# Dense K loaded with Q and spread on GpSimd into block-diagonal form, in a chunked attention + routed experts kernel

**Profile.** One profiled execution on the slowest core, in us unless ns is written; L12 is line 12 of the kernel. 1 busy time (PEld: TensorE's weight loads), 2 busy tenths in 40 slices (PEclk: granted clock), 3 DMA queues, 4 the chain that ended last, 5 costly groups with the idle time before them and its releaser, 6 DMA issues.

```text
span 1091.4 us, 16546 instructions
## 1 busy us (share of the span) xinstructions
PE 1005.6 (92%) x5930; PEld 823.9 (75%) x5931; DVE 460.2 (42%) x793; ACT 258.8 (24%) x407; POOL 182.1 (17%) x133
## 2 busy tenths in 40 slices
PE   5788935899999999997499999999999999999998
PEld 4677834788888888886388888888878888888886
DVE  6444663212212222211665454554545545455444
ACT  2223314122211221121122222222222222222221
POOL 3020240677100540000930100100100010000000
PEclk9878976999999999999699999999999999999999
DMA  9999955433411241110310110110001011001000
GB/s 213 235 263 292 293 197 190 178 131 132 160 44 46 84 149 48 38 48 22 113 39 1 39 39 1 39 40 1 12 28 39 1 39 39 1 1 39 1 1 38
DMA packets 30836, 90.41 MB, mean 83 GB/s; under 512 B 4928, under 2 KB 4928, under 8 KB 30784
## 3 DMA queue, kind: packets, MB, share of 16 engines
q1 hardware_dynamic: 15888, 46.61, 15.6%
q0 software_dynamic: 9216, 33.03, 8.9%
q10 hardware_dynamic: 5680, 10.01, 2.4%
HBM read 66.31 MB, written 23.33 MB: 82 GB/s over the span
## 4 chain that ended last, share of the span: by engine, by line
PE 50%; DVE 1%; DMA 0%; issue 0%; ACT 0%; POOL 0%; POOLq 0%
PE psA L1078 8%; PE psA L1079 8%; PE psR L1093 8%; PE psA L1080 8%; PE psR L1092 8%; PE psR L1094 8%; PE psG L1067 1%; DVE gx L1148 1%; DVE g L1173 0%; DMA gx<-ys,slot_all 0%; DVE gxl L1152 0%; POOL gx L1035 0%; DVE g L1170 0%; DVE g L1175 0%; DVE staging L1161 0%
## 5 line engine op out<-in xcount | busy, mean ns | idle before, releaser
L1078 PE MATMUL psA<-gxh,W 128*128 128x512 f32 x384 | 154.8, 403 | 4.4 <-DVE g L1175 2.9
L1080 PE MATMUL psA<-gxh,W 128*128 128x512 f32 x384 | 152.8, 398 | 0.9 <-issue 0.9
L1079 PE MATMUL psA<-gxl,W 128*128 128x512 f32 x384 | 153.3, 399 | 0.0
L1092 PE MATMUL psR<-W,gh 128*128 128x512 f32 x384 | 152.1, 396 | 0.0
L1093 PE MATMUL psR<-W,gh 128*128 128x512 f32 x384 | 152.0, 396 | 0.0
L1094 PE MATMUL psR<-W,gl 128*128 128x512 f32 x384 | 151.9, 396 | 0.0
L1129 ACT ACTIVATE g<-g 128x512 f32<-128x512 f32 x96 | 60.7, 632 | 293.3 <-DVE g L1170 293.3
L1170 DVE TENSOR_SCALAR g<-psA 128x512 f32<-128x512 f32 x96 | 66.3, 691 | 134.9 <-PE psA L1080 134.5
L814 PE MATMUL psH<-W,xh 128*128 x216 | 89.8, 416 | 7.0 <-DVE xl L923 3.5
L1177 DVE TENSOR_TENSOR gl<-g,gh 128x512 fp32r<-128x512 f32 x96 | 66.6, 694 | 67.0 <-ACT gh L1131 67.0
L885 ACT ACTIVATE h<-psH 128x512 f32<-128x512 f32 x54 | 32.3, 598 | 249.9 <-PE psH L816 249.9
(11 more groups left out here) (162 smaller groups left out, 1299.6 us busy)
## 6 DMA issues: line engine op xcount, KB each, us to landing
qk_in<-in_qk SPq DMA_DIRECT2D x48, 384.0 KB, 12.7
v_win<-in_v SPq DMA_DIRECT2D x48, 260.0 KB, 11.2
staging<-in_moe_w POOLq DMA_DIRECT2D x10, 1024.0 KB, 5.8
rows<-xs SPq DMA_DIRECT2D x28, 256.0 KB, 2.6
ys<-y ACTq DMA_DIRECT2D x26, 256.0 KB, 2.0
out<-staging SPq DMA_DIRECT2D x24, 256.0 KB, 2.0
staging<-in_moe_w_in POOLq DMA_DIRECT2D x4, 1024.0 KB, 6.2
staging<-in_moe_w_out POOLq DMA_DIRECT2D x4, 1024.0 KB, 5.8
```

The lines of the kernel that those rows point to most:

```text
L1078: nc.tensor.matmul(psA[f % 2][:, :], w_in_at(0, kk, f), xh[j][:, kk, :], start=(kk == 0), stop=False)
L1079: nc.tensor.matmul(psA[f % 2][:, :], w_in_at(0, kk, f), xl[j][:, kk, :], start=False, stop=False)
L1080: last = nc.tensor.matmul(psA[f % 2][:, :], w_in_at(1, kk, f), xh[j][:, kk, :], start=False, stop=(kk == KD - 1))
L1092: nc.tensor.matmul(psR[t][:, :], gh[f % 4][:, rows], w_out_at(0, f), start=(f == 0), stop=False)
```

**Starting point.**

| what | value |
|---|---|
| time, median of 3 runs | 1091.1 us (1086.04 to 1096.28) |
| profiled execution | 1093.02 us, span 1091.4 us |
| mean granted TensorE clock | 0.956 of full |
| TensorE busy, whole span | 1005.6 us (92%) |
| GpSimd busy, whole span | 182.1 us (17%) |
| score matmuls, first and last start | 7.4 and 135.7 us |
| matmul records up to 160 us | 1,956, or 81.5 for each of 24 tiles |
| GpSimd waiting for slots before it scatters | 116.8 us in 4 waits |

**Computes.**

```python
for c in range(nc):                       # 24 chunks of 32 tokens
    q_c = q[:, :, c_start:c_end]
    k_full = concat([mem_k, k[:, :, l_start:r_end]], axis=2)
    v_full = concat([mem_v, v[:, :, l_start:r_end]], axis=2)
    a = softmax(scale * q_c @ k_full.T)
    out[:, :, c_start:c_end] = a @ v_full
# x: (3072, 512)
logits = x @ w_gate + modality_bias[modality_id]
e_idx = argmax(logits); gate_w = softmax(logits)[e_idx]
moe = gate_w * (relu(x @ w1[e_idx]) @ w2[e_idx])       # 512 -> 1024 -> 512
out = elu(moe @ w_in) @ w_out                          # 512 -> 2048 -> 512
```

**Change tried.** The host no longer repeats the overlapping keys: for each head pair a tile has 160 key columns (128 tokens, 24 halo tokens, 8 memory keys) instead of 4 x 64 = 256, with both heads of a pair on their own 64 partitions, behind Q in one row of 1,152 floats (before: 1,536). One transfer over all 128 partitions brings it, in place of two over 64. GpSimd builds the block-diagonal windows in one of two buffers `k_diag`, by multiplying the dense K by a column of ones and zeros (`half`), two column blocks times (tokens, memory): four instructions a tile, 2,048 columns in all. GpSimd's scatters of a batch now stand between these instructions. V still comes as two transfers over 64 partitions; its rows in DRAM are padded from 1,040 to 1,152 floats, of which 1,040 are loaded. The zeros of all four V buffers are set by VectorE.

```diff
--- before.py
+++ after.py
@@ -55,8 +55,10 @@
 SCATTER_LAG = TPB + 5
 X_BUFS = 2 * TPB
 Q_COLS = PAIRS * P
-K_COLS = PAIRS * CPT * KEYS
+K_ROW = P + HALO + MEM
+K_COLS = PAIRS * K_ROW
 V_COLS = CPT * PAIRS * (HD + 1)
+V_PITCH = -(-V_COLS // 128) * 128
 
 
 class Chain:
@@ -127,7 +129,9 @@
             return ctx.enter_context(nc.semaphore(name))
 
 
-        qk_in = [sb(f"qk_in{j}", [P, K_COLS + Q_COLS + K_COLS]) for j in range(NBUF)]
+        qk_in = [sb(f"qk_in{j}", [P, Q_COLS + K_COLS]) for j in range(NBUF)]
+        k_diag = [sb(f"k_diag{j}", [P, 2, PAIRS, CPT, KEYS]) for j in range(2)]
+        half = sb("half", [P, 2])
         v_win = [sb(f"v_win{j}", [P, 2, V_COLS]) for j in range(NBUF)]
         shifted = [sb(f"shifted{j}", [P, HEADS, KEYS]) for j in range(2)]
         probs = [sb(f"probs{j}", [P, HEADS, KEYS]) for j in range(2)]
@@ -225,28 +229,25 @@
         slots_ready = sem("slots_ready")
         scattered = [sem(f"scattered{n}") for n in range(X_BUFS)]
         setup, warmed = sem("setup"), sem("warmed")
-        zeros_set = [sem(f"zeros_set{n}") for n in range(2)]
+        zeros_set, halves_ready, k_copied = sem("zeros_set"), sem("halves_ready"), sem("k_copied")
         counted, tables = sem("counted"), sem("tables")
         pads_ready, pads_written = sem("pads_ready"), sem("pads_written")
         ranks_known = sem("ranks_known")
         block = ctx.enter_context(nc.Block())
 
         def k_of(g, r, c):
-
-            whole = qk_in[g % NBUF][:, :]
-            return bass.AP(whole.tensor, whole.offset + KEYS * (CPT * r + c), [whole.ap[0], [K_COLS + Q_COLS, 2], [1, KEYS]])
+            return k_diag[g % 2][:, :, r, c, :]
 
         def q_of(g, r, c):
-            at = K_COLS + P * r + CHUNK * c
+            at = P * r + CHUNK * c
             return qk_in[g % NBUF][:, at:at + CHUNK]
 
         def v_of(g, r, c):
             at = (HD + 1) * (PAIRS * c + r)
             return v_win[g % NBUF][:, :, at:at + HD + 1]
 
-        def empty_halves(j):
-            return (qk_in[j][HD:P, 0:K_COLS], qk_in[j][0:HD, K_COLS + Q_COLS:2 * K_COLS + Q_COLS],
-                    v_win[j][HD:P, 0, :], v_win[j][0:HD, 1, :])
+        def empty_v(j):
+            return (v_win[j][HD:P, 0, :], v_win[j][0:HD, 1, :])
 
         @block.sync
         def _(sp):
@@ -254,12 +255,12 @@
                 j = g % NBUF
                 if g >= NBUF:
                     sp.wait_ge(scored, g - NBUF + 1)
-                sp.dma_start(qk_in[j][0:HD, 0:K_COLS + Q_COLS], qk[g, 0:HD]).then_inc(qk_loaded[j], 16)
-                sp.dma_start(qk_in[j][HD:P, K_COLS:2 * K_COLS + Q_COLS], qk[g, HD:P]).then_inc(qk_loaded[j], 16)
+                    sp.wait_ge(k_copied, 4 * (g - NBUF + 1))
+                sp.dma_start(qk_in[j][:, :], qk[g]).then_inc(qk_loaded[j], 16)
                 if g >= NBUF:
                     sp.wait_ge(summed, g - NBUF + 1)
-                sp.dma_start(v_win[j][0:HD, 0, :], v[g, 0:HD]).then_inc(v_loaded[j], 16)
-                sp.dma_start(v_win[j][HD:P, 1, :], v[g, HD:P]).then_inc(v_loaded[j], 16)
+                sp.dma_start(v_win[j][0:HD, 0, :], v[g, 0:HD, 0:V_COLS]).then_inc(v_loaded[j], 16)
+                sp.dma_start(v_win[j][HD:P, 1, :], v[g, HD:P, 0:V_COLS]).then_inc(v_loaded[j], 16)
 
             sp.wait_ge(pool_consts, 3)
             sp.dma_start(xs[SPARE:SPARE + P, :], zeros[:, :]).then_inc(pads_written, 16)
@@ -272,6 +273,12 @@
 
         @block.gpsimd
         def _(pool):
+            nc.gpsimd.memset(half[:, :], 1.0).then_inc(halves_ready, 1)
+            pool.wait_ge(halves_ready, 1)
+            nc.gpsimd.affine_select(out=half[:, 0:1], in_=half[:, 0:1], compare_op=ALU.is_gt, fill=0.0, base=HD,
+                                    pattern=[[0, 1]], channel_multiplier=-1).then_inc(halves_ready, 1)
+            nc.gpsimd.affine_select(out=half[:, 1:2], in_=half[:, 1:2], compare_op=ALU.is_ge, fill=0.0, base=-HD,
+                                    pattern=[[0, 1]], channel_multiplier=1).then_inc(halves_ready, 1)
             nc.gpsimd.memset(ident[:, :], 0.0).then_inc(pool_consts, 1)
             nc.gpsimd.memset(ones[:, :], 1.0).then_inc(pool_consts, 1)
             nc.gpsimd.memset(zeros[:, :], 0.0).then_inc(pool_consts, 1)
@@ -293,12 +300,6 @@
             nc.gpsimd.iota(expert_id[:, :, :], [[0, E], [1, E]], base=0, channel_multiplier=0,
                            allow_small_or_imprecise_dtypes=True).then_inc(pool_consts, 1)
 
-            pool.wait_ge(pool_consts, 11)
-            for j in range(2, NBUF):
-                for n, half in enumerate(empty_halves(j)):
-                    nc.gpsimd.memset(half, 0.0).then_inc(zeros_set[1], 1)
-                    pool.wait_ge(zeros_set[1], 4 * (j - 2) + n + 1)
-
             def scatter(b):
                 pool.wait_ge(slots_ready, b + 1)
                 for t in range(TPB):
@@ -307,8 +308,26 @@
                         out=xs[:, :], out_offset=bass.IndirectOffsetOnAxis(ap=slot_now[:, g:g + 1], axis=0),
                         in_=x[:, g % X_BUFS, :], in_offset=None).then_inc(scattered[g % X_BUFS], 16)
 
-            for b in range(BATCH):
-                scatter(b)
+            def windows(g):
+
+                j = g % NBUF
+                pool.wait_ge(qk_loaded[j], 16 * (g // NBUF + 1))
+                if g >= 2:
+                    pool.wait_ge(scored, g - 1)
+                k_cols = qk_in[j][:, Q_COLS:Q_COLS + K_COLS]
+                dense = k_cols.ap[0]
+                tokens = bass.AP(k_cols.tensor, k_cols.offset, [dense, [K_ROW, PAIRS], [CHUNK, CPT], [1, WIN]])
+                memory = bass.AP(k_cols.tensor, k_cols.offset + P + HALO, [dense, [K_ROW, PAIRS], [0, CPT], [1, MEM]])
+                for n in range(2):
+                    nc.gpsimd.tensor_scalar(k_diag[g % 2][:, n, :, :, 0:WIN], tokens, half[:, n:n + 1], None, ALU.mult).then_inc(k_copied, 1)
+                    nc.gpsimd.tensor_scalar(k_diag[g % 2][:, n, :, :, WIN:KEYS], memory, half[:, n:n + 1], None, ALU.mult).then_inc(k_copied, 1)
+
+            pool.wait_ge(halves_ready, 3)
+            for g in range(N_TILES):
+                windows(g)
+                if g >= SCATTER_LAG and (g - SCATTER_LAG) % TPB == 0:
+                    scatter((g - SCATTER_LAG) // TPB)
+            scatter(BATCH - 1)
             for n in range(X_BUFS):
                 pool.wait_ge(scattered[n], 16 * (N_TILES // X_BUFS))
 
@@ -319,9 +338,8 @@
             def score(g):
 
                 j, use = g % NBUF, g // NBUF
-                if g < NBUF:
-                    pe.wait_ge(zeros_set[g // 2], 4 * (g % 2 + 1))
-                pe.wait_ge(qk_loaded[j], 32 * (use + 1))
+                pe.wait_ge(qk_loaded[j], 16 * (use + 1))
+                pe.wait_ge(k_copied, 4 * (g + 1))
                 if g >= 2:
                     pe.wait_ge(shifted_ready, g - 1)
                 for r in range(PAIRS):
@@ -364,6 +382,8 @@
 
                 j, use = g % NBUF, g // NBUF
                 pe.wait_ge(v_loaded[j], 32 * (use + 1))
+                if g < NBUF:
+                    pe.wait_ge(zeros_set, 2 * (g + 1))
                 if g >= 1:
                     pe.wait_ge(x_ready, g)
                 pe.wait_ge(probsT_ready, g + 1)
@@ -458,9 +478,9 @@
 
             s = Chain(dve, setup)
             s.link(nc.vector.memset(warm[:, :], 0.0))
-            for j in range(2):
-                for half in empty_halves(j):
-                    nc.vector.memset(half, 0.0).then_inc(zeros_set[0], 1)
+            for j in range(NBUF):
+                for part in empty_v(j):
+                    nc.vector.memset(part, 0.0).then_inc(zeros_set, 1)
             s.link(nc.vector.memset(chosen[:, :, :], 0.0))
             s.link(nc.vector.memset(scan_keep[:, :, :], 1.0))
             s.link(nc.vector.memset(scan_keep[:, :, 0], 0.0))
@@ -1235,16 +1255,17 @@
     n_chunks = SEQ // CHUNK
     halo = ((0, 0), (0, 0), (LEFT, RIGHT), (0, 0))
     k_pad, v_pad = np.pad(k, halo), np.pad(v, halo)
-    q_t = q.reshape(BATCH, PAIRS, 2, TPB, P, HD).transpose(0, 3, 2, 5, 1, 4).reshape(N_TILES, 2, HD, Q_COLS)
-    k_w = np.stack([np.concatenate([k_pad[:, :, CHUNK * n:CHUNK * n + WIN], mem_k], axis=2) for n in range(n_chunks)], axis=2)
-    k_w = k_w.reshape(BATCH, PAIRS, 2, TPB, CPT, KEYS, HD).transpose(0, 3, 2, 6, 1, 4, 5).reshape(N_TILES, 2, HD, K_COLS)
-    qk = np.stack([np.concatenate([k_w[:, 0], q_t[:, 0]], axis=2), np.concatenate([q_t[:, 1], k_w[:, 1]], axis=2)], axis=1)
+    q_t = q.reshape(BATCH, PAIRS, 2, TPB, P, HD).transpose(0, 3, 2, 5, 1, 4).reshape(N_TILES, P, Q_COLS)
+    k_w = np.stack([np.concatenate([k_pad[:, :, P * t:P * t + P + HALO], mem_k], axis=2) for t in range(TPB)], axis=2)
+    k_w = k_w.reshape(BATCH, PAIRS, 2, TPB, K_ROW, HD).transpose(0, 3, 2, 5, 1, 4).reshape(N_TILES, P, K_COLS)
+    qk = np.concatenate([q_t, k_w], axis=2)
     v_w = np.stack([np.concatenate([v_pad[:, :, CHUNK * n:CHUNK * n + WIN], mem_v], axis=2) for n in range(n_chunks)], axis=2)
```

(3 more changed lines are left out.)

**Outcome.** The edit cost 3.5% of the run time.

The kernel after takes 1129.18 us (median of 4 runs, 1127.62 to 1131.1) against 1091.14 us: a ratio of 1.0349, 95% interval 1.0297 to 1.0402, so 3.5% slower. The profiled execution has a span of 1126.1 us, 34.7 us more than before. All of it lies in the attention stage: the last score matmul starts at 170.4 us in place of 135.7 us, and from there to the end both spans have 955.7 us. The last score is used as a measure of the stage from here on. It comes from one profiled execution of each kernel, and that measure moves too: the executions of the kernel before lie between 1082 and 1099 us, and with idle GpSimd instructions added to it the last score started at 131.7 us. Differences of less than about 5 us in it say little.

A forecast was written before the change was run, and what follows sets the result against it. The prediction took the transfers to bound the attention stage, at 5.5 us a tile. 1091.1 less 19.5 for the dense K, plus 4 for scatter stalls and the first tile, gave about 1075.5 us, range 1063 to 1096 us.

The forecast's parts named there:

- the price of the multiplication: GpSimd, attention stage: four multiplications of 2,048 columns in all, estimated at 2.3 us a tile from a 1.91 us pass.
- hidden behind the two K buffers: Attention stage: GpSimd's 2.3 us a tile would not delay TensorE, except where six scatter issues stand before the next multiplication.
- The other side: GpSimd: column operand and short runs cost 4.60 us per 2,048 columns, kernel about 1101 us; slower by over 1% 0.11.
- the first tile: Start of the attention stage: the first tile waits some 2 us more.
- The second term: Attention stage: six scatter issues before a multiplication hold up TensorE by 2 to 3 us at each of two places.
- the dense K relieves them: Attention-stage loads: 1.12 MB a tile instead of 1.32, 4.7 us instead of 5.5, so 19 to 20 us less over 24 tiles.
- The tail: Routing tables and all stages after attention: claimed to stay as they were.
- The rate: Attention-stage loads: may rise from 239 GB/s with one transfer over 128 partitions, but little of a rise would be kept.

**Why the prediction was wrong.**

**Main cause, shown.** The kernel became slower, by 3.5%, because GpSimd became the bound of the attention stage: its four multiplications take 6.24 us a tile (2.520 and 0.598 us, twice each), where a tile took (135.7 - 7.4) / 23 = 5.6 us before, from the first score matmul to the last. With the multiplications left out and the loads kept, the last score matmul starts at 119.0 us in place of 170.4 us (135.7 us in the kernel before). With nothing but a second operation in the same instructions, an added 0.0, the 896 columns take 1.02 us, GpSimd needs 2.79 us a tile, and the kernel takes 1091.0 us in place of 1129.2. With GpSimd's scatter issues set one by one between the tiles, the last score starts at 116.7 us with both column blocks in the quick form, at 130.9 with one of them slow and at 167.6 with both.

**The step that failed: the price of the multiplication.** The prediction put 2.3 us a tile, from a GpSimd pass over 2,048 columns that took 1.91 us in the profile before. It treated that row as the price of any pass with one tensor operand. But the instruction of that row is a multiplication by 1.0 *and* an addition of 0.0, and the change multiplies only. A multiplication alone costs 2.45 to 2.53 us for 896 columns, one with a second operation 0.94 to 1.04 us, whatever the operand (at most 0.08 us for the column) and the runs (at most 0.10 us for 56 against contiguous). The term measured 6.24 us, 2.7 times as much, and so the multiplications were not hidden behind the two K buffers, as the prediction had it. In the quick form they took 2.79 us, near the 2.3.

**The other side was named, with the wrong reason.** The prediction said that a column operand and short runs might cost what the two-operand pass does, 5.8 to 6 us a tile and 1101 us, with slower by over 1% at a chance of 0.11. GpSimd did become the bound, at 6.24 us of multiplications and 6.7 us with the scatter issues (161.4 us over 24 tiles). Neither the column nor the runs are the reason. The time was a further 28 us out, because this price was too low as well: 6.24 us for the 2,048 columns, not 4.60. One score follows another every (170.4 - 11.4) / 23 = 6.9 us in place of 5.6, which is 30.7 of the 34.7 us that the profiled executions lie apart. The other 4.0 us are the first tile, which waits for its multiplications; the prediction had some 2 us for it.

Of such passes the Trainium skill (GPSIMD Engine Reference, 4.1 Engine selection) says that elementwise work with one input runs roughly at line rate and with two inputs about half as fast as on VectorE. For copies and for multiply-and-add the runs here agree roughly (a copy of 64x896 took GpSimd 0.93 us and VectorE 0.66), and for two inputs nearly (4.60 us for 2,048 columns on GpSimd, 0.69 us for 512 on VectorE, so 2.2 against 1.4 ns a column). They disagree for one-input work with a single operation: multiply, add and maximum took 2.45 to 2.48 us for 896 columns, and the multiplication 2.5 ns a column against 0.83 with an addition. The measurement decides.

**The second term, sized too small: scatters in front of K.** Where six scatter issues stand before the next tile's multiplication, the prediction allowed 2 to 3 us of idle TensorE at two places, about 4 us in all with the first tile. With the quick multiplication, TensorE idled 8.16 and 8.77 us there. At the first place GpSimd waited 2.57 us for the routing, a wait that the prediction left out, issued six scatters in 7.6 us, and multiplied only then. TensorE came back at a granted clock of 0.50. Issuing the scatters one by one, and the first of them two tiles later, took the last score from 131.8 to 116.7 us and the kernel from 1091.0 to 1077.8 us; the share of the spacing and that of the later start were not measured apart. In the kernel as changed this second cause is hidden by the first: with the same move of the issues alone it still takes 1125.5 us.

**What held.** The loads held up the scores before (TensorE waited 21.2 us for Q and K, at a DMA share of 1.03), and the dense K relieves them. The prediction put that at 19.5 us for 24 tiles. With quick multiplications and the scatters moved as above, the last score starts 19.0 us earlier than before (116.7 against 135.7). That the two agree so well is luck: the profiled execution of that kernel was the fastest of its seven (1073.95 us, median 1077.8), and that of the kernel before was at 1093.02. By the ratio of the times, 0.9907 (0.9872 to 0.9941), the gain is 10 us, with 6 to 14 possible, where the prediction had 15.6 in all. So the forecast of 1075.5 us is near what the idea gives when GpSimd's part is done well. It isn't what this change gives. The tail did stay as it was (955.7 us from the last score in both). The rate did rise with one transfer over all 128 partitions, with the multiplications left out: 298, 263 and 245 GB/s in the three windows from 10 to 40 us, against 233 to 236 with two over 64. Little of it was kept, as TensorE was busy 9.44 of 10 us in the second of them. The Trainium skill (DMA: Bandwidth & Descriptors, Rules for kernel authors) says that two transfers to disjoint halves of the partitions don't gain by being apart and that one over 128 should be used; the traces agree, also for halves in flight from two queues, which moved 221 to 239 GB/s between 40 and 80 us, no more than from one queue, and made the kernel before 1.2% slower. The V rows at a padded pitch, alone, changed nothing (ratio 0.9993, 0.9959 to 1.0026).

**What stays open.** Why GpSimd's form with one operation is slow. Two multiplications took 0.94 us and two additions 3.21 us for 896 columns, so the count of operations isn't the whole rule, and no run here looks inside. That the form is slow is shown; why it is slow is not. Each of these prices comes from two instructions of one execution, but those of the change itself from 48, between 2.512 and 2.533 us.

**What to carry to other kernels.**

Price an instruction by a row of the very same form: same engine, same number of arithmetic operations, same operands. On GpSimd a multiplication alone cost 2.4 to 2.6 times as much as one with an added zero (896 columns), so write the second operation or use a copy. Before work that TensorE waits for is given to an engine with bursts of its own (here six scatter issues, 7.6 us), add up both for each tile, compare with the present pace, and place the burst's parts one by one, after what they wait for is done. When one engine's sum has become the bound, mending a second fault alone shows next to nothing (3.6 us here, within the noise), while after the first is mended the same edit is worth 13 us.

**What the runs showed that was not expected.**

- GpSimd, 896 float32 columns on 128 partitions: copy 0.93 us; two multiplications or multiply-and-add by constants 0.94 (1.04 in runs of 56); column times plus zero 1.01 to 1.02; multiply, add or maximum alone 2.45 to 2.48; column times alone 2.52; two additions 3.21. On 64 partitions the copy and the multiplication by the column took as long as on 128.
- Loads over 64 partitions moved 221 to 242 GB/s at a DMA share of 1.02 to 1.04 while no scatter ran, from one queue or from two. With Q and K in one transfer over 128 partitions the mixed stream moved 290 to 298 GB/s from 10 to 20 us and 242 to 266 from 20 to 40 us, at shares of 1.02 or more.
- After 8.16 us without a matmul TensorE was granted half its clock (0.50 from 70 to 80 us), so that its next 32 score records took 1.93 us in place of 1.09. A long stall isn't needed for that: in the kernel before the clock was 0.53 from 100 to 110 us, after a wait of 2.49 us.
